# Attention values in two groups of six matmuls, scores three steps ahead

### What is the reference?

```python
mask = q_bucket[:, :, :, None] == k_bucket[:, :, None, :]
scores = scale * np.matmul(q, k.transpose(0, 1, 3, 2))
scores = np.where(mask, scores, -1000000000.0)
scores = scores - np.max(scores, axis=-1, keepdims=True)
attn = np.exp(scores)
attn = attn / (np.sum(attn, axis=-1, keepdims=True) + 1e-09)
out = np.matmul(attn, v)
...
g = h * np.tanh(log1p(exp(h)))      # h = x @ w_in
...                                 # then out += P[:, e] * (relu(x @ w1[e]) @ w2[e])
```

### Which lines change?

The 12 value matmuls of a chunk come in two groups of six, in the steps with i = 1 and i = 4. Scores run three steps ahead. The bits of the next pair come one step earlier (s = 7), right behind the scores and ahead of the first value group. ScalarE, in steps with i = 1, does its exponentials, the query masks and `spread` ahead of the copy `move_left`; VectorE no longer has a special order in the step with the bits.

```diff
+    AHEAD = 3
+    VALUES_AT = {1: range(3), 4: range(3, QT)}
...
-        def values(c, part):
+        def values(c, kts):
...
-            for kt in (2 * part, 2 * part + 1):
+            for kt in kts:
...
         def step(n):        # TensorE
-            if s == 8 and pair + 1 < PAIRS:
+            if n + AHEAD < STEPS:
+                scores(n + AHEAD)
+            if s == 7 and pair + 1 < PAIRS:
                 pair_bits(pair + 1)
-            if s == 9 and pair + 1 < PAIRS:
-                values(w - 1, i // 2)
-                scores(n + 2)
-            else:
-                if n + 2 < STEPS:
-                    scores(n + 2)
-                if w >= 1 and i in (1, 3, 5):
-                    values(w - 1, i // 2)
+            if w >= 1 and i in VALUES_AT:
+                values(w - 1, VALUES_AT[i])
             turn(n)
             if w >= 1 and i == 3:
                 reciprocals(w - 1)
...
         def step(n):        # VectorE
-            if s == 8 and pair + 1 < PAIRS:
+            if n + AHEAD < STEPS:
+                clamp(n + AHEAD)
+            if s == 7 and pair + 1 < PAIRS:
                 query_bits(pair + 1)
                 key_bits(pair + 1)
-                move_right(n)
-                clamp(n + 2)
-                return
-            if n + 2 < STEPS:
-                clamp(n + 2)
             if w >= 2 and i == 0:
                 normalise(w - 2)
             move_right(n)
...
         def step(n):        # ScalarE
+            if i == 1:
+                if n + AHEAD < STEPS:
+                    exponentials(n + AHEAD)
+                if s == 7 and pair + 1 < PAIRS:
+                    query_mask(pair + 1)
+                if w >= 1:
+                    spread(w - 1)
             move_left(n)
-            if w >= 1 and i == 1:
-                spread(w - 1)
-            if s == 8 and pair + 1 < PAIRS:
-                query_mask(pair + 1)
-            if n + 2 < STEPS:
-                exponentials(n + 2)
+            if i != 1 and n + AHEAD < STEPS:
+                exponentials(n + AHEAD)
             if w >= 1 and i == 4:
                 move_recips(w - 1)
```

More of the change, by code:

```diff
@@ L154, in score_item @@
     def score_item(n):
-        if n < 2:
+        if n < AHEAD:
             return 2 + n
-        pair, s = divmod(n - 2, PS)
-        return 4 + 13 * pair + s + (s > 7 if pair + 1 < PAIRS else 0)
+        pair, s = divmod(n - AHEAD, PS)
+        return 2 + AHEAD + 13 * pair + s + (s > 7 if pair + 1 < PAIRS else 0)
     def bits_item(pair):
-        return 4 + 13 * (pair - 1) + 8 if pair else 1
+        return 2 + AHEAD + 13 * (pair - 1) + 8 if pair else 1
     def parts(h, n):
@@ L338, in turn @@
                 last.then_inc(turns_ready, 1)
-        def values(c, part):
+        def values(c, kts):
             pair = c // 2
-            if part == 0:
+            if kts[0] == 0:
                 pe.wait_ge(left_moved, CS * c + CS)
@@ L353, in values @@
                                      start=(kt == 0), stop=(kt == QT - 1))
-            if part == 2:
+            if kts[-1] == QT - 1:
                 last.then_inc(out_ready if c < CHUNKS - 1 else shared.values_done, 1)
@@ L399, in tensor @@
             pe.transpose(turn_ps[0][:, 0:P], ident[:, :], ident[:, :])
-        scores(0)
-        scores(1)
+        for m in range(AHEAD):
+            scores(m)
         for n in range(STEPS):
@@ L408, in tensor @@
         hidden_tile(pe, shared, shared.hid[0], 0, 0)
-        values(CHUNKS - 1, 0)
-        values(CHUNKS - 1, 1)
-        values(CHUNKS - 1, 2)
+        values(CHUNKS - 1, range(QT))
         reciprocals(CHUNKS - 1)
@@ L516, in vector @@
         key_bits(0)
-        clamp(0)
-        clamp(1)
+        for m in range(AHEAD):
+            clamp(m)
         for n in range(STEPS):
@@ L615, in scalar @@
         act.wait_ge(eps_set, 1)
-        for m in range(2):
+        for m in range(AHEAD):
             exponentials(m)
```

### What does the profiler show before the change?

One profiled execution on the slowest core, in us unless ns is written; L12 is line 12 of the kernel. 1 busy time (PEld: TensorE's weight loads), 2 busy tenths in 40 slices (PEclk: granted clock), 3 DMA queues, 4 the chain that ended last, 5 costly groups with the idle time before them and its releaser, 6 DMA issues.

```text
span 1502.3 us, 19719 instructions
## 1 busy us (share of the span) xinstructions
PE 1494.8 (99%) x7687; PEld 1284.0 (85%) x7687; DVE 701.3 (47%) x1247; ACT 555.3 (37%) x1031; POOL 559.8 (37%) x416
## 2 busy tenths in 40 slices
PE   8999999999999999999999999999999999999999
PEld 6666667888888888998899988999889988999888
DVE  7777773111122466654444444444444444444444
ACT  7777776444453521324223122231222312223221
POOL 5644654444443632315233152241532405324030
PEclk9999999999999999999999999999999999999999
DMA  6444323233330201011010110110101101011011
GB/s 195 124 122 113 104 73 129 96 99 98 98 99 28 73 1 57 14 43 56 1 57 21 36 57 0 57 42 16 57 1 56 44 13 57 1 57 53 5 40 59
DMA packets 38284, 88.31 MB, mean 59 GB/s; under 512 B 4848, under 2 KB 7024, under 8 KB 38192
## 3 DMA queue, kind: packets, MB, share of 16 engines
q1 hardware_dynamic: 37824, 86.92, 18.5%
q10 hardware_dynamic: 368, 0.14, 0.0%
HBM read 79.37 MB, written 3.15 MB: 55 GB/s over the span
## 4 chain that ended last, share of the span: by engine, by line
PE 99%; DVE 1%; issue 0%; POOL 0%; POOLq 0%; DVEq 0%
PE ps L1060 12%; PE ps L1059 12%; PE ps L1058 12%; PE wide_ps L990 10%; PE wide_ps L992 10%; PE wide_ps L991 10%; PE ps L336 5%; PE ps L351 5%; PE wide_ps L644 3%; PE ps L697 3%; PE wide_ps L645 3%; PE ps L698 3%; PE wide_ps L646 3%; PE ps L699 3%; PE wide_ps L310 3%; PE wide_ps L311 2%
## 5 line engine op out<-in xcount | busy, mean ns | idle before, releaser
L1060 PE MATMUL ps<-w_lo,ge_hi 128*128 128x512 f32 x768 | 300.5, 391 | 0.0
L1059 PE MATMUL ps<-w_hi,ge_lo 128*128 128x512 f32 x768 | 300.2, 391 | 0.0
L1058 PE MATMUL ps<-w_hi,ge_hi 128*128 128x512 f32 x768 | 299.7, 390 | 0.0
L937 POOL TENSOR_TENSOR w_lo<-stage_a,w_hi 128x512 fp32r<-128x512 f32 x64 | 63.6, 1014 | 514.0 <-ACT w_hi L1153 514.0
L1333 DVE SCALAR_TENSOR_TENSOR out_sb<-ps,route,out_sb 128x512 f32<-128x512 f32 x168 | 126.1, 751 | 228.4 <-PE ps L1060 228.4
L1189 ACT ACTIVATE ge_hi<-c 128x384 fp32r<-128x384 f32 x192 | 96.9, 525 | 296.3 <-DVE c L1295 167.5
L1060 PEld LDWEIGHTS ps<-w_lo,ge_hi 128*128 128x128 f32 x768 | 144.2, 188 | 30.2
L1059 PEld LDWEIGHTS ps<-w_hi,ge_lo 128*128 128x128 f32 x768 | 144.2, 188 | 28.6
L1058 PEld LDWEIGHTS ps<-w_hi,ge_hi 128*128 128x128 f32 x768 | 144.4, 188 | 28.2
L990 PE MATMUL wide_ps<-xa_hi,w_hi 128*128 128x384 f32 x448 | 150.6, 336 | 0.1
L992 PE MATMUL wide_ps<-xa_hi,w_lo 128*128 128x384 f32 x448 | 150.3, 335 | 0.0
(11 more groups left out here) (159 smaller groups left out, 2948.2 us busy)
## 6 DMA issues: line engine op xcount, KB each, us to landing
staged<-slices SPq DMA_DIRECT2D x44, 512.0 KB, 3.5
stage_a<-slices SPq DMA_DIRECT2D x32, 512.0 KB, 5.2
stage_b<-slices SPq DMA_DIRECT2D x64, 256.0 KB, 2.7
q_raw<-q_t SPq DMA_DIRECT2D x14, 384.0 KB, 3.1
k_raw<-k_t SPq DMA_DIRECT2D x14, 384.0 KB, 4.1
q_pair<-q_t SPq DMA_DIRECT2D x16, 192.0 KB, 3.3
k_pair<-k_t SPq DMA_DIRECT2D x16, 192.0 KB, 3.7
q_mask<-q_st SPq DMA_DIRECT2D x16, 192.0 KB, 3.1
```

The costliest lines, as they stand in the source:

```text
L1058: pe.matmul(bank, ge_hi[:, f, rows], w2_hi[:, f, :], start=(f == 0), stop=False)
L1059: pe.matmul(bank, ge_lo[:, f, rows], w2_hi[:, f, :], start=False, stop=False)
L1060: last = pe.matmul(bank, ge_hi[:, f, rows], w2_lo[:, f, :], start=False, stop=(f == 3))
```

### What were the times without the change?

| what | before |
|---|---|
| median of the runs | 1504.46 us |
| profiled execution, its own time | 1504.5 us |
| its span | 1502.3 us |
| PE busy | 1494.8 us (99%) |
| DVE busy | 701.3 us (47%) |
| ACT busy | 555.3 us (37%) |
| chain that ended last, by engine | PE 99%, DVE 1% |
| granted TensorE clock in the window 20 to 320 us | 1.00 |
| ACT busy in the slice 160 to 180 us | 15.26 of 20 us |
| one step's four score matmuls, in the chain | 0.69 us |
| compare for the query bits, 64x768 (L434), mean | 1023 ns |

### What was predicted before the run?

TensorE was taken to bound the attention, its chain without a gap. Savings of 7.3 us less 3.3 us of added waits gave 4.0 us, hence 1500.6 us, range 1498.0 to 1504.5 us.

### What happened to the run time?

The edit hardly moved the run time (+0.24%).

The changed kernel takes 1507.49 us (median of 14 runs, 1504.67 to 1508.49) against 1504.28 us for the kernel before, run beside it: a ratio of 1.0024, 95% interval 1.0017 to 1.0031. It is slower by 0.24%, some 3.2 us.

What follows compares the result with a forecast made beforehand.

Steps and rivals of the forecast that it cites:

- Its way to slower: ScalarE copies late in every chunk behind exponentials and spread or reciprocals, 0.5 us and more in 15 chunks: 1508 us; slower 0.12.
- The saving: TensorE value groups: one fewer saves 0.30 us in 15 chunks, bits leading into values 0.4 us in seven pairs; 7.3 us.
- the other steps just fit: Steps other than those with the bits and two at the attention's end: copies arrive in time, no cost counted.
- the wait at the bits: Step with the bits: ScalarE takes 3.9 us, TensorE has 3.6 us of work; waits 0.3 us seven times, 2.1 us.
- The end: End of the attention: two steps without scores or values between transposes wait for copies, about 0.6 us each, 1.2 us.

Runs made afterwards that it cites:

- the short masks: Changed kernel, but from the third pair on only the first 128 of 768 query mask columns are made: 1502.32 us, ratio 0.9988 to the kernel before.
- the three edits together: Changed kernel with query masks of 128 columns from the third pair, reciprocals' copy at i = 3, exponentials two ahead in the first ten steps: 1501.38 us.

### Why was the prediction wrong?

The prediction was 1500.6 us, 3.9 us faster than the 1504.46 us known then, with a range up to 1504.5 us (its own sum gives 4.0 us); measured were 1507.49 us against 1504.28 us, slower by 0.24%, an outcome to which it gave a chance of 0.12. Its way to slower, copies 0.5 us late in every chunk, said 1508 us. That this is near is in part luck: such copies cost 0.22 us a chunk, and the rest came from elsewhere.

**The main cause.** TensorE now waits for ScalarE's copy of the left half of the transposed block, which the change puts behind two masks and the spread of the reciprocals (and an exponential, which ends before the masks can begin). In each chunk that has the bits (the matmuls from which the masks of the next two heads are made) TensorE stands 0.56 us. The transposes behind it take 0.85 us instead of 0.66 us, and their first weights are loaded 0.03 us ahead of them instead of 0.17 us. With five sixths of the mask work left out in six of the seven such steps, the chunk fell from 15.13 to 14.44 us and the kernel from 1507.49 to 1502.32 us (4.1 us of it in the stretch of the fourteen chunks between the first and the fifteenth reciprocals; the rest is not the edit's). Moving one piece did not help: with the spread alone put back behind the copy, the wait fell to 0.16 us, but the next copy came late instead and the chunk still took 15.04 us. Nor is it the amount of ScalarE's work alone: a chunk with bits had 11.67 us of it before, when TensorE was busy throughout, and has 11.82 us now. What is new is that so much of it stands ahead of one copy; the masks put back behind the copy were not tried.

**The saving was right.** The prediction took 0.15 us to start a group of values, 0.15 us to end it, and so 0.30 us a chunk and 0.40 us more where the bits lead into values. Six matmuls took 2.09 us, as its sum has it (12 passes of 0.161 us and 0.15 us), and behind the bits, without a start of their own, 1.94 us. By that sum a chunk should fall from 13.25 to 12.95 us and one with bits from 14.91 to 14.21 us. With the short masks the latter took 14.44 us, of which 0.22 us are the late copies told below ("the other steps just fit"): the sum closes. With the short masks, the earlier copy of the reciprocals and two exponentials ahead at the start, the kernel took 1501.38 us, 3.0 us below the kernel before, and a chunk without bits, in which nothing is left out, 13.07 instead of 13.25 us. So the groups save; the gain was given back. No run prices a group by itself: with three groups again on top of these edits the kernel took 1511.14 us, but most of that was another late copy.

The Trainium skill, "TensorEngine Tiling (Array Packing)", section "Key Properties", says that a change of the tiling mode drains TensorE. The values run as 128x64 tiles and the transposes behind them as 128x128, and the trace agrees with a price at the switch: 0.80 us behind a group, 0.66 us elsewhere. The drain itself is in no row.

**The step that was mis-sized: the wait at the bits.** The prediction set 3.9 us on ScalarE's side against 3.6 us on TensorE's, a wait of 0.3 us. ScalarE's side took 3.98 us (from 197.55 us, the end of the bits, to 201.53 us). TensorE's own terms add up to 3.44 us (1.94 values, 0.81 transposes, 0.69 scores); the 3.6 us had not taken off the start of the group, though the prediction names it as saved. And a late release costs more than the time stood: 0.19 us of weight load. Together 0.75 us a step instead of 0.3 us, and over six chunks of the stretch some 2.7 us.

**The step that failed: "the other steps just fit".** They don't. In every chunk the transposes of the step with i = 0 took 0.82 us and those with i = 3 0.72 us, 0.22 us together, 3.1 us over fourteen chunks; it is the rival that the prediction named (copies late in every chunk), at less than half its price. With the copy of the reciprocals moved to the step with i = 3 the chunk fell by 0.09 us: that much was ScalarE's left copy. The rest of the wait at i = 0 is by the timeline VectorE's right copy, which stands behind a clamp; that, and the cause of the 0.06 us at i = 3, were only read, not tried.

**The step that was missing: the start.** Three exponentials before the first left copy and two more before the second make TensorE stand 0.35 and 0.70 us. With two ahead in the first ten steps, the first score to the end of the first reciprocals fell from 22.87 to 21.52 us at the same clock, 1.35 us; 0.63 us of it was lost again in the chunk that makes up the exponential. With this edit alone, and at the half clock that the profile of the kernel before had there, that piece took 22.46 us, in the kernel before 22.52 us: the edit gives back the whole start. The prediction has no term for it.

**The end was right.** The prediction had 1.2 us for two steps with neither scores nor values between their transposes; from the last but one reciprocals to the next layer it takes 4.09 us instead of 3.12 us, 0.97 us more. With the values in three groups again, on top of three other edits, this was gone: from the fifteenth to the sixteenth reciprocals 10.37 us, before 10.38 us, in the changed kernel 11.35 us.

**The sum.** This adds up what the traces show; it is no further proof. In the fourteen chunks the saving is 8 times 0.30 us and 6 times 0.70 us, 6.6 us. Against it stand the late copies, 14 times 0.21 us, 2.9 us, and the further excess of the six chunks with bits, 0.71 us each (15.13 less 14.21 and 0.21 us), 4.3 us. The balance is 0.6 us, as the stretch shows (195.99 less 195.39 us). With 0.97 us at the end and 1.35 us at the start this makes 2.9 us of the 3.2 us between the medians; 0.3 us stay open.

### What carries over to other kernels?

When an engine that is the bound gets longer uninterrupted pieces, the engines that serve it must answer within the short steps between them: lay their queues out instruction by instruction for the fullest step, not by their share of busy time (ScalarE was busy 78% of the chunk with the bits before and after). An engine that runs in order makes what stands in front of a copy part of the copy, and moving one piece behind it may only pass the wait on to the next copy. Count the fill and the drain of a deeper run-ahead too: here they were worth 2.3 us, more than half of the forecast gain.

### What did the runs show of the hardware?

The same subtraction on VectorE (64x768, both inputs in SBUF) at the start took 2.34 us in one profile and 0.95 us in the other, and GpSimd's subtraction beside it the other way round. First the timeline of the kernel before, then of the changed one:

```profile
8.42 1.81 POOL L241 TENSOR_TENSOR k_mask<-k_pair,k_hi 64x768 fp32r<-64x768 f32 x1 [0.25 <-ACT k_hi L612]
8.71 2.34 DVE L514 TENSOR_TENSOR k_mask<-k_pair,k_hi 64x768 fp32r<-64x768 f32 x1
```

```profile
8.35 0.95 DVE L507 TENSOR_TENSOR k_mask<-k_pair,k_hi 64x768 fp32r<-64x768 f32 x1
8.73 2.26 POOL L244 TENSOR_TENSOR k_mask<-k_pair,k_hi 64x768 fp32r<-64x768 f32 x1 [0.28 <-ACT k_hi L609]
```

The one that started first, by 0.3 to 0.4 us, was done in 1.81 or 0.95 us, and the other took longer than that engine does when it is first; with it goes when the first score begins (13.16 or 11.50 us). In the six profiles of the experiments GpSimd is first, and the first score begins between 13.08 and 13.30 us. The Trainium skill, "SBUF — State Buffer", section "Who interferes with whom", says that a VectorE instruction with two SBUF inputs contends with a GpSimd instruction that reads SBUF, and that the first to issue has the shared port pair. These two profiles agree: VectorE's 2.34 us end 0.82 us after GpSimd's subtraction, and GpSimd's 2.26 us end 1.69 us after VectorE's.

After the wait for that first score the granted clock stood at 0.50 from 14 to 16 us in the profile of the kernel before, that is the 1.2 GHz level, while in the profile of the three edits together it was 1.00 throughout, although TensorE had stood for 2.71 us there and 2.47 us before. With two exponentials ahead alone it had stood for 2.10 us, and the clock was 0.50. What decides between the two was not tried. From the first score to the end of the first reciprocals the kernel with two exponentials ahead takes 22.46 us in the one case and 21.52 us in the other, about a microsecond, as much as the change itself does in several of its parts.
